# Attention products in five places a turn, gate columns behind the first scores, and products of cleared memory at the start

## The edit

On PE the attention's groups of a turn are put into five places instead of six: the scores of unit u+1 move from the end of turn u to the place before `dense(u, 3)`, the last levels of unit u from the start of turn u+1 to the end of turn u, and `dense(u, 3)` and `dense(u, 4)` follow each other with nothing between. DVE, ACT and POOL are reordered to match; on POOL the first level of unit u+1 now stands before `beta_keys(u + 1)`. The gate's column products go to places (-1, 3) to (0, 2). `ksq` and `told` become the memory of `rest`, with waits that keep their uses apart, and `am` has four slots behind its first in place of three. Before everything else PE multiplies cleared `state` with itself eight times, 128x128 by 128x512, into bank UP. The diff, cut to its core:

```diff
+ARING = 4
-        ksq = sbuf(at, "ksq", [P, H, D])
-        am = sbuf(at, "am", [P, 1 + RING, 2, HH, R])
+        am = sbuf(at, "am", [P, 1 + ARING, 2, HH, R])
-        told = sbuf(at, "told", [P, H, D])
+        ksq = told = rest
...
         def gates_of(u, at):
-            return {1: (0,), 2: (1, 2), 3: (3,), 4: (4, 5)}.get(at, ()) if u == 0 else ()
+            return {(-1, 3): (0,), (-1, 4): (1,), (0, 0): (2,), (0, 1): (3,), (0, 2): (4, 5)}.get((u, at), ())
...
# POOL
             def turn(u):
-                if live(u):
-                    first_level(u)
                 if live(u + 2):
                     square(u + 2)
                 if live(u + 1):
                     beta_mask(u + 1)
-                if live(u + 1):
+                    first_level(u + 1)
                     beta_keys(u + 1)
                 if live(u + 2):
                     normalise(u + 2)
...
# ACT
             def take_told(d):
                 act.wait_ge(q["told_done"], d + 1)
+                act.wait_ge(q["left_done"], min(d + 2, UNITS))
                 since(act, q["y_done"], d)
...
# DVE
             def last_part(u):
                 dve.wait_ge(q["left_done"], u + 1)
+                since(dve, q["told_taken"], u)
...
             def take_rest(d):
...
+                dve.wait_ge(q["summed"], min(d + 4, UNITS))
...
             def turn(u):
                 if live(u):
-                    take_scores(u, 0)
-                    take_scores(u, 1)
-                if live(u - 1):
-                    last_part(u - 1)
+                    pick_part(u, 1)
                 dense(u, 0)
+                if live(u + 2):
+                    sums(u + 2)
                 if 0 <= u - 1 <= UNITS:
                     take_rest(u - 1)
                 if live(u):
-                    turn_first(u)
+                    pick_part(u, 2)
                 dense(u, 1)
-                if live(u):
-                    pick_part(u, 1)
-                if live(u + 2):
-                    sums(u + 2)
-                dense(u, 2)
                 if live(u - 1):
                     take_error(u - 1)
                 if live(u):
-                    pick_part(u, 2)
-                dense(u, 3)
+                    pick_part(u, 3)
+                dense(u, 2)
+                if live(u + 1):
+                    take_scores(u + 1, 0)
+                    take_scores(u + 1, 1)
                 if live(u - 1):
                     take_T(u - 1)
                 if live(u):
-                    pick_part(u, 3)
+                    pick_part(u, 4)
+                dense(u, 3)
                 dense(u, 4)
                 if live(u):
-                    pick_part(u, 4)
+                    last_part(u)
+                if live(u + 1):
+                    turn_first(u + 1)
                 if 0 <= u - 1 <= UNITS:
                     take_change(u - 1)
                 dense(u, 5)
...
# PE
             def scores(u):
-                since(pe, q["y_taken"], u - 1)
+                since(pe, q["y_taken"], u - 2)
...
             def questions(d):
                 pe.wait_ge(q["kT_taken"], min(d + 3, UNITS))
+                pe.wait_ge(q["scores_taken"], 2 * min(d + 3, UNITS))
...
             def turn(u):
                 step = 0 <= u - 1 <= UNITS
                 if live(u - 1):
-                    last_left(u - 1)
-                    next_pair(u - 1, 5)
+                    whole_t(u - 1)
+                if live(u):
+                    first_pair(u)
                 dense(u, 0)
                 if step:
                     past_values(u - 1)
                 if live(u - 1):
-                    whole_t(u - 1)
+                    whole_x(u - 1)
+                if live(u):
+                    next_pair(u, 2)
                 dense(u, 1)
                 if live(u + 1):
                     key_transposes(u + 1)
-                if live(u):
-                    first_pair(u)
-                if live(u - 1):
-                    whole_x(u - 1)
-                dense(u, 2)
                 if live(u - 1):
                     errors(u - 1)
                 if live(u):
-                    next_pair(u, 2)
-                dense(u, 3)
+                    next_pair(u, 3)
+                dense(u, 2)
+                if live(u + 1):
+                    scores(u + 1)
                 if live(u - 1):
                     final(u - 1)
                 if live(u):
-                    next_pair(u, 3)
+                    next_pair(u, 4)
+                dense(u, 3)
                 dense(u, 4)
                 if step:
                     told_values(u - 1)
                 if live(u):
-                    next_pair(u, 4)
+                    last_left(u)
+                    next_pair(u, 5)
                 if step:
                     questions(u - 1)
                     answers(u - 1)
                     changes(u - 1)
                 dense(u, 5)
-                if live(u + 1):
-                    scores(u + 1)
-
+
+            pe.wait_ge(q["state_clear"], 1)
+            clear = state[:].rearrange("p b j e -> p (b j e)")
+            for n in range(8):
+                mm(psum[:, UP, :], clear[:, 0:P], clear[:, P:P + 512], start=True, stop=True)
             pe.wait_ge(q["const_in"], 64)
             pe.wait_ge(q["key_pad_clear"], 1)
-            pe.wait_ge(q["state_clear"], 1)
             for u in range(-1, last_turn() + 1):
                 turn(u)
```

More of the change, by code:

```diff
@@ L864, in dense @@
             def dense(u, at):
-                if u == 0 and at in (2, 4):
-                    take_gate_rows(at // 2 - 1)
+                if u == 0 and at in (1, 3):
+                    take_gate_rows(at // 2)
                 for i in folds_ended(u, at):
@@ L895, in turn @@
             def turn(u):
-                if live(u - 1):
-                    take_x(u - 1, 5)
-                dense(u, 0)
-                if live(u - 1):
-                    take_whole_t(u - 1)
-                dense(u, 1)
                 if live(u):
@@ L904, in turn @@
                 if live(u - 1):
+                    take_whole_t(u - 1)
+                dense(u, 0)
+                if live(u):
+                    take_right(u, 2)
+                if live(u - 1):
                     take_whole_x(u - 1)
+                if live(u):
+                    take_x(u, 2)
+                dense(u, 1)
                 if live(u + 1):
                     take_kT(u + 1)
-                dense(u, 2)
-                if live(u):
-                    take_right(u, 2)
-                    take_x(u, 2)
-                dense(u, 3)
                 if live(u):
@@ L915, in turn @@
                     take_x(u, 3)
+                dense(u, 2)
+                if live(u):
+                    take_right(u, 4)
+                    take_x(u, 4)
+                dense(u, 3)
                 dense(u, 4)
@@ L919, in turn @@
                 if live(u):
-                    take_right(u, 4)
-                    take_x(u, 4)
+                    take_x(u, 5)
                 if 0 <= u - 1 <= UNITS:
@@ L996, in take_scores @@
                 dve.wait_ge(q["mask_ready"], u + 1)
-                since(dve, q["y_done"], u - RING + 2)
-                near = 1 + u % RING
+                since(dve, q["y_done"], u - ARING + 2)
+                near = 1 + u % ARING
                 nc.vector.tensor_tensor(
@@ L1247, in dense @@
             def dense(u, at):
-                if u == 0 and at == 5:
+                if u == 0 and at == 4:
                     take_gate()
@@ L1481, in last_left @@
                 since(pe, q["t_ready"], u)
-                since(pe, q["place_ready"], ranked_by(u + 1))
                 for j in range(HH):
@@ L1515, in whole_t @@
                 pe.wait_ge(part_ready[LV], u + 1)
+                since(pe, q["place_ready"], ranked_by(u + 1))
                 pe.wait_ge(x_taken[LV], u + 1)
@@ L1600, in answers @@
                             mm(y_of(slot_of(d, x))[lanes_of(o ^ x), j, :], told[rows_of(x), o * HH + j, :],
-                               am[rows_of(x), 1 + u % RING, o, j, :], start=False, stop=True,
+                               am[rows_of(x), 1 + u % ARING, o, j, :], start=False, stop=True,
                                skip_group_check=True)
@@ L1679, in down, with ranks @@
                     last.then_inc(q["down_done"], 1)
-            def ranks(c):
+            def ranks(c, u):
                 pe.wait_ge(q["hot_ready"], c + 1)
+                pe.wait_ge(part_ready[LV], min(u + 1, UNITS))
                 since(pe, q["place_ready"], c)
@@ L1733, in dense @@
                     if c and k == RANK:
-                        ranks(c - 1)
+                        ranks(c - 1, u)
                     if c == C - 1 and k == PLACED:
@@ L1807, in up_expert @@
                         if f:
-                            ranks(C - 1)
+                            ranks(C - 1, UNITS)
                     if is_early(n, EARLY) and n and f:
```

## The computation

```python
# attention: B, H, S, D = 4, 8, 768, 48; delta rule over time, state [B, H, D, D]
k_n = k / (norm(k) + 1e-6)
for t in range(S):
    y[:, :, t] = q_t @ state                       # einsum 'bhd,bhde->bhe'
    v_old = state^T @ k_t
    state += beta_t * outer(k_t, v_t - v_old)
# x: [3072, 384], y with the heads side by side
x = ((x @ w1) * (x @ w2)) @ w3 @ w_out             # d_ff = 1024
# mixture of 8 experts, one expert per token
logits = x @ w_gate + modality_bias[modality_id]
e = argmax(logits); g = softmax(logits)[e]
out = g * (relu(x @ moe2_w1[e]) @ moe2_w2[e])
```

## The kernel as it stood

| | before |
|---|---|
| time, median of 3 runs | 859.14 us (857.46 to 861.34) |
| time of the profiled execution | 859.48 us |
| its span | 857.6 us |
| PE busy | 812.3 us, 95% |
| DVE busy | 496.1 us, 58% |
| ACT busy | 341.8 us, 40% |
| POOL busy | 315.5 us, 37% |
| PE busy from 60 to 120 us | 55.3 of 60 us |
| PE busy from 200 to 500 us | 294.5 of 300 us |
| granted clock, mean | 0.993 |

### Its profile

How to read it: one execution, slowest core, us unless ns; L and a number is a source line. 1 busy time by engine, 2 the same in 40 slices (tenths; PEclk the granted TensorE clock), 3 DMA queues, 4 the chain that set the end, 5 groups by cost and what they waited for, 6 DMA issues and landing times.

```text
span 857.6 us, 29536 instructions
## 1 busy us (share of the span) xinstructions
PE 812.3 (95%) x11982; PEld 667.4 (78%) x11983; DVE 496.1 (58%) x909; ACT 341.8 (40%) x631; POOL 315.5 (37%) x365
## 2 busy tenths in 40 slices
PE   4898979999999999999999999999899999999995
PEld 1555557788778877887788779898799989998894
DVE  2777776766776677667767741457362333533331
ACT  2544454545654464446545632233231223312220
POOL 6445554544444444444444200940222222222221
PEclk9999999999999999999999999999999999999998
DMA  8535312110232122111211020142711110111111
GB/s 270 161 105 138 91 40 65 44 43 21 65 105 56 24 62 79 43 40 46 79 34 34 21 57 15 44 162 68 315 38 47 38 46 28 46 37 39 43 37 32
DMA packets 55914, 59.12 MB, mean 69 GB/s; under 512 B 28408, under 2 KB 48136, under 8 KB 54896
## 3 DMA queue, kind: packets, MB, share of 16 engines
q1 hardware_dynamic: 52272, 46.92, 18.6%
q0 software_dynamic: 3520, 10.44, 3.9%
HBM read 42.37 MB, written 10.63 MB: 62 GB/s over the span
## 4 chain that ended last, share of the span: by engine, by line
PE 82%; DVE 7%; POOL 4%; issue 3%; ACT 2%; DMA 0%; SPq 0%; POOLq 0%; DVEq 0%; ACTq 0%
PE banks L1657 23%; PE banks L1816 13%; PE banks L1832 13%; PE banks L1675 11%; PE banks L1849 3%; PE banks L1460 2%; PE banks L1620 2%; PE banks L1506 2%; DVE xr L1082 2%; PE banks L1600 2%; PE banks L1578 2%; POOL nm L624 1%; POOL inv L628 1%; PE banks L1567 1%; PE banks L1588 1%
## 5 line engine op out<-in xcount | busy, mean ns | idle before, releaser
L1657 PE MATMUL banks<-xr,w12r 128*128 128x512 f32 x864 | 223.9, 405 | 1.5 <-DVE xr L1082 1.5
L1657 PEld LDWEIGHTS banks<-xr,w12r 128*128 128x128 f32 x864 | 156.7, 189 | 38.5 <-DVE xr L1082 3.6
L1816 PE MATMUL banks<-experts,xsr 128*128 (+1 forms) x486 | 120.2, 400 | 1.2 <-DVE xsr L1244 1.2
L1832 PE MATMUL banks<-experts,hTr 128*128 (+1 forms) x624 | 116.1, 341 | 1.5 <-DVE hTr L1346 1.5
L1675 PE MATMUL banks<-kept,hr 128*128 128x392 f32 x576 | 112.5, 347 | 0.0
L1832 PEld LDWEIGHTS banks<-experts,hTr 128*128 128x128 f32 x624 | 108.4, 188 | 1.8 <-issue 1.7
L1816 PEld LDWEIGHTS banks<-experts,xsr 128*128 128x128 f32 x486 | 89.2, 188 | 20.9 <-DVE xsr L1244 1.4
L1675 PEld LDWEIGHTS banks<-kept,hr 128*128 128x128 f32 x576 | 100.6, 188 | 2.0
L750 ACT ACTIVATE inv<-banks 128x512 f16<-128x512 f32 x96 | 57.2, 596 | 90.5 <-PE banks L1473 46.2
L612 POOL TENSOR_TENSOR kb<-keys,beta_sb 128x384 f32<-128x384 f32 x24 | 21.7, 905 | 181.5 <-PE banks L1610 181.5
L1008 DVE TENSOR_TENSOR picked<-inv,masks_sb 128x512 f16<-128x512 f16 x96 | 51.6, 537 | 57.9 <-ACT inv L750 57.2
(11 more groups left out here) (182 smaller groups left out, 1286.3 us busy)
## 6 DMA issues: line engine op xcount, KB each, us to landing
raw<-in_moe_w SPq DMA_DIRECT2D x6, 1536.0 KB, 8.5
kq<-in_qT SPq DMA_DIRECT2D x24, 256.0 KB, 2.7
kept_rows<-rows SPq DMA_DIRECT2D x7, 770.0 KB, 5.5
vals<-in_v SPq DMA_DIRECT2D x25, 192.0 KB, 3.1
kraw<-in_k SPq DMA_DIRECT2D x24, 192.0 KB, 2.7
w3T<-in_w3T SPq DMA_DIRECT2D x8, 512.0 KB, 4.9
w<-in_w SPq DMA_DIRECT2D x8, 384.0 KB, 3.9
xT<-yT SPq DMA_DIRECT2D x96, 32.0 KB, 2.0
```

What stands on the lines that cost most here:

```text
L1657: last = mm(psum[:, UP + w, :], w12r[:, p, w, k, j * P:(j + 1) * P], xr[:, r, k, :], start=(k == 0 and p == r), stop=(k == KT - 1 and p == 1))
L1816: last = mm(psum[:, f, :], xsr[:, w, p, k, :], experts[:, bass.ds(slot * (2 * WE) + at, FF // 2)], start=(k == 0 and p == r), stop=(k == K ...
L1832: last = mm(psum[:, 4 + w, 0:DM], hTr[:, p, k, :], experts[:, bass.ds(slot * (2 * WE) + at, DM)], start=(k == 0 and p == r), stop=(k == FT ...
```

## Timing with the edit

New time over old: 0.9913, so faster.

The changed kernel took 851.11 us (median, 850.19 to 852.16); the kernel before, run beside it, 858.74 us. The ratio is 0.9913, with a 95% interval of 0.9898 to 0.9927: 7.6 us or 0.9% faster.

What follows compares the result with a forecast made beforehand. It took the matmul engine (PE) as almost full, with small idle time in short waits outside the first 30 us. 859.1 + 1.5 (start) - 3 (waits) - 3 (merging) = 854.6 us, called 855.5 us; range 850.5 to 861.5 us.

Steps and rivals of the forecast that it cites:

- The start: PE's opening: cleared-memory products end near 12.5 us, 3 us after the keys; faster transposes and scores return 1.3: +1.5 us.
- its two cases: The eight cleared-memory products as sixteen instructions: 15 us at 0.94 us each, or 7.5 us at 0.47 us each.
- The waits: PE's waits for the corrections: about half of 9.4 us goes, -4 us, less 1 us for GpSimd's order: -3 us.
- The 1 us taken off: Deduction from the -4 us of saved waits, because the first level now stands before the next keys on GpSimd.
- The merging: Two of six dense pieces run back to back on PE: half a 0.26 us weight-load gap saved in 24 turns, -3 us.
- The strongest way to the other side: Eight products stay slow to 16.7 us, opening slips 6 us, saved waits return as vector-engine waits: 864 us; slower 0.12.

## Review

### Why the prediction was right

The kernel went from 858.7 to 851.1 us; 855.5 us were forecast, in a range of 850.5 to 861.5 us. Direction and range held, but the gain was more than twice the one forecast (7.6 us against 3.6 us), the greater chance had gone to a change within 0.5% (0.46 against 0.42), all three terms were mis-sized, and a cause that moves 3 to 4 us was not in the sum.

**The main cause.** The new order of PE's groups makes the gain, in the turns where dense layers and attention alternate. From the first dense product to the last product of the attention the kernel took 394.0 us where it had taken 402.4 us, and 7.5 of these 8.4 us come off time in which PE counts as busy. The runs side by side (profiled executions, in us; "stops" are PE's idle time that no wait explains, and "shared stretch" is the one just named):

| kernel | span | stops | span less stops | PE busy, shared stretch | PE idle there |
|---|---|---|---|---|---|
| old order (before) | 857.6 | 2.1 | 855.5 | 396.0 | 6.4 |
| old, eight products ahead | 860.4 | 3.8 | 856.6 | 395.7 | 7.1 |
| old, the eight made 8 columns wide | 860.9 | 3.8 | 857.1 | 395.7 | 7.2 |
| old, 128 tiny products ahead | 858.3 | 1.2 | 857.1 | 394.3 | 6.6 |
| new order, eight products (the change) | 849.9 | 2.0 | 847.9 | 388.5 | 5.5 |
| new, the eight made 8 columns wide | 850.0 | 1.7 | 848.3 | 387.9 | 6.1 |
| new, 128 tiny products ahead | 854.0 | 5.2 | 848.8 | 387.9 | 10.5 |
| new, nothing ahead | 855.0 | 5.5 | 849.6 | 390.1 | 10.0 |
| new, nothing ahead, gate columns as before | 854.5 | 4.6 | 849.9 | 389.8 | 9.5 |
| the change with one group put back between the dense pieces | 865.7 | 4.2 | 861.5 | 395.6 | 8.6 |

With one group of products put back between the two dense pieces, and nothing added, the kernel took 866.7 us, 15.6 us more, and PE's busy time in the shared stretch rose from 388.5 to 395.6 us. A dense piece that stops for a group and starts again costs 0.41 us a turn there (median turn 20.68 against 20.27 us), 7.8 us in the 19 turns of that stretch. That its last products then no longer overlap the next piece's first is my reading; no run shows it apart. Against the old order, whose groups were composed otherwise, a turn is 0.28 us shorter (20.55 us): 5.3 us in the 19 turns. The waits that the profile lists fell by 2.1 us. About 0.9 us is only work done earlier: by the first dense product the new order has three more groups behind it (errors and two pairs, 0.45 and twice 0.42 us in the timeline, some of it overlapped); this is an estimate. The three come near the 8.4 us, but they are an estimate of its parts and not a measurement of each.

**What the order alone gives.** With the products of cleared memory and the move of the gate columns both undone, the kernel took 855.5 us, only 3.2 us less than before. Its PE stops four times between 178 and 452 us, 4.6 us in all, waiting for nothing but its own instructions, which are brought in blocks of 256 (in the ten traces 42 of the 45 stops stand at the same place of such a block, and PE went on 1.2 to 1.6 us after its packet had ended). The kernel before has 2.1 us of such stops and the changed kernel 2.0 us, all before 118 us. With the stops taken off, the new order in five places is 5.6 to 9.2 us shorter than the old one in every pair of the table. The eight products of cleared memory take the late stops away, and not by warming PE. Made 8 columns wide in place of 512, with the same number of instructions, they left the time at 852.0 us; made 128 tiny products, exactly one block of 256 instructions, the time was 856.5 us and the four stops were back, as with no products at all (855.6 us). That the change came with a number of instructions that suits its order is luck: nothing in the forecast counts them. With no products ahead the new order takes 855.5 us, just the forecast, but for a reason that was not in it.

**The start: +1.5 us forecast.** The step was that the products of cleared memory end near 12.5 us, delay the keys by 3 us and give 1.3 us back. (Halfway between its two cases would be 13.0 us.) They ended at 10.4 us, the keys were delayed by 0.85 us, the first pair came 0.5 us earlier. The folding did begin 3.5 us later (31.9 against 28.4 us): PE waited 1.6 us for the gate's rows at 28.8 us, and in the new order two more groups stand before the first folding, with a wait of 0.8 us. The folding turns, 15.9 to 18.9 us each where they were 17.2 to 20.1 us, won most of it back, and the dense layers began 0.6 us later: +0.6 us in place of +1.5 us. As work for the clock the products are worth nothing measurable: with the slow opening of the narrow products the dense layers began at 126.8 us in place of 126.6 us.

**The waits: -3 us forecast.** The step was that half of the waits for the corrections would go. They did, from 11.1 to 6.6 us in all. Before the dense layers began the waits came back under other names (3.3 us for `rest` before the key transposes, 1.6 us for the gate's rows, 1.2 us for its weights); only the 2.1 us in the dense turns stayed won. The 1 us taken off because the first level stands before the next keys on GpSimd did not show: PE waited for GpSimd's keys nowhere behind the start. Right in kind, about 1 us too large.

**The merging: -3 us forecast.** The step was half of one idle gap of 0.26 us of a weight load, in 24 turns. The idle row was the wrong measure. Most of the cost lies inside rows that count as busy: 24 products take 4.57 us, two pieces of 12 take 2.40 us each. It was also taken for 24 turns, and dense pieces and attention share only 19. Measured -5.3 us against the old order, and 7.8 us when undone in the new one.

**The strongest way to the other side** was that the eight products stay slow almost to their end. They took 8.65 us, so that did not happen; its other half, saved waits that return as waits for the vector engine, did in part (the 3.3 us above).

**What stays open.** In the old order, 256 instructions ahead gave 859.1 us against 858.3 us, 32 gave 861.9 and 862.4 us. The stops stand at the ends of blocks there too, but they make only 1.7 us of the loss with 32, and the dense layers start 2.1 to 2.8 us later in all three traces. With the 128 tiny products the keys came late in the old order and not in the new one (11.4 and 9.3 us, against 9.4 us before), so part of that may be chance. A stop is seen where PE has used up a block less than 1.2 to 1.6 us after the packet with the next one has ended, in all 42 stops that stand at the end of a block in the ten traces; what makes a packet start late at some blocks and early at others is not shown.

### What to carry to other kernels

On a matmul engine that looks full, count how often long runs of products are cut by short dependent groups: a cut cost 0.3 to 0.4 us here though no row showed it as idle, and joining two runs paid more than removing waits. Before crediting a few added or removed instructions with what they were meant for, look for idle time marked "issue" in the middle of a group of equal small products, and repeat the run with as many instructions that do nothing: with 24,000 products and weight loads on one engine, 32 instructions ahead gained 4.5 us in one order and lost 3.2 us in the other, some two thirds of each through such stops. A difference of 0.5% between two orders is not a verdict on the orders until the stops of the instruction stream have been compared.

### What the runs showed of the hardware that was not expected

PE can run out of instructions in straight code without a branch. The stops lasted 0.2 to 1.9 us, fell mostly into bursts of small products (six groups of 16 or 32 in 2.5 us), and moved with the count of instructions ahead, with a period of 256. A block of 16 KB took 0.9 to 1.9 us to bring, mostly about 1.0 us, and PE never went past a block's start less than 1.2 us after that. Time that counts as busy can hold a cost: in the turns with dense pieces and attention the new order took 7.5 us less of it, and only about 0.9 us of work (an estimate) had moved out of them.
